# Attention with a mixture of experts: row sums inverted through DRAM, and the last 64 keys' halves multiplied at once

## The edit

The inverse sums of the four full chunks are written to a small tensor in DRAM, and read back broadcast to the 64 partitions of each head into rows in SBUF (two buffers, by the parity of the pair); VectorE multiplies them from there. GpSimd's widening copy and the four transposes of each pair are gone. For the last chunk of keys, which holds 64 keys, the 128 rows of the transposed probabilities hold the 64 keys twice: V is laid out with these keys twice, GpSimd writes the scaled tail of the probabilities twice side by side for the tail queries, and VectorE puts the lo half into the first 64 partitions of the hi tile, so that one product takes the place of two. At the start TensorE multiplies a tile of zeros before the identity and the masks are there, and three times more after the first scores. Diff, cut to its core:

```diff
...
+        warm_up, top = place("warm_up", [P, P], F32R, top)
...
         inv_sum, top = place("inv_sum", [P, CHUNKS, 2], F32, top)
-        inv_wide, top = place("inv_wide", [P, FULL, 2, D], F32, top)
+        inv_rows = [None] * 2
+        for r in range(2):
+            inv_rows[r], top = place(f"inv_rows{r}", [P, FULL * P], F32, top)
         x_moved, top = place("x_moved", [P, S], F32, top)
...
+        inv_d = nc.dram_tensor("inv_d", (2, FULL, 2, P), F32, kind="Internal").ap()
...
+        last_probs, top = place("last_probs", [P, P], F32, top)
...
-        inv_wide_ready = sem("inv_wide_ready")
-        inv_spread = sem("inv_spread")
+        inv_kept = sem("inv_kept")
+        inv_spread = [sem(f"inv_spread{r}") for r in range(2)]
...
+            def spread_inverse(p):
+                r = p % 2
+                sp.wait_ge(inv_ready, p + 1)
+                sp.dma_start(inv_d[r].rearrange("c h p -> p (c h)"), inv_sum[:, 0:FULL, :].rearrange("p c h -> p (c h)"),
+                             allow_slow_non_contiguous=True).then_inc(inv_kept, 16)
+                wait(sp, x_scaled, p - 1)
+                sp.wait_ge(inv_kept, 16 * (p + 1))
+                for h in range(2):
+                    sp.dma_start(inv_rows[r][h * D:(h + 1) * D, :].rearrange("p (c q) -> p c q", q=P),
+                                 inv_d[r, :, h, :].partition_broadcast(D)).then_inc(inv_spread[r], 16)
             def load_w1(s):
...
             load_qk(2)
+            spread_inverse(0)
             for p in range(2, PAIRS):
                 if p + 1 < PAIRS:
                     load_qk(p + 1)
                 load_v(p)
+                spread_inverse(p - 1)
...
+            spread_inverse(PAIRS - 1)
...
-            nc.gpsimd.memset(prob_sum[:, FULL, 1, 0:1], 1.0)
-            nc.gpsimd.memset(probs[FULL][:, :, :], 0.0).then_inc(zeroed, 1)
+            nc.gpsimd.memset(prob_sum[:, FULL, 1, 0:1], 1.0).then_inc(zeroed, 1)
             def sum_gates():
...
-                nc.gpsimd.tensor_scalar(probs[FULL][:, 0, 0:S], probs[FULL][:, 0, 0:S], inv_sum[:, FULL, 0:1], 1.0,
-                                        ALU.mult, ALU.mult).then_inc(tail_scaled, 1)
-            def widen_inverse(p):
-                pool.wait_ge(inv_ready, p + 1)
-                wait(pool, inv_spread, p)
-                nc.gpsimd.tensor_copy(inv_wide[:, :, :, :],
-                                      inv_sum[:, 0:FULL, :].unsqueeze(3).to_broadcast([P, FULL, 2, D])).then_inc(inv_wide_ready, 1)
+                nc.gpsimd.tensor_scalar(probs[FULL][:, 0, 0:FULL * P], probs[FULL][:, 0, 0:FULL * P], inv_sum[:, FULL, 0:1], 1.0,
+                                        ALU.mult, ALU.mult)
+                nc.gpsimd.tensor_scalar(last_probs.rearrange("p (n w) -> p n w", n=2),
+                                        probs[FULL][:, 0, FULL * P:S].unsqueeze(1).to_broadcast([P, 2, TAIL]),
+                                        inv_sum[:, FULL, 0:1], 1.0, ALU.mult, ALU.mult).then_inc(tail_scaled, 1)
...
-                if 0 < t < PAIRS:
-                    widen_inverse(t - 1)
                 if t > 0:
                     scale_tail(t - 1)
                 if t > 2:
                     x_lo_of(t - 3)
                 if t == PAIRS:
-                    widen_inverse(t - 1)
...
-                wait(dve, inv_wide_ready, p)
+                wait(dve, inv_kept, 16 * p)
                 wait(dve, tail_scaled, p)
                 nc.vector.reciprocal(inv_sum[:, :, :], sum_eps[:, :, :]).then_inc(inv_ready, 1)
             def transposed_lo(p, c, n):
                 dve.wait_ge(t_hi[n], CHUNKS * p + c + 1)
                 src, dst = t_probs(n, c, pT_lo)
-                nc.vector.tensor_tensor(dst, src, t_probs(n, c, pT_hi)[1].bitcast(F32),
-                                        ALU.subtract).then_inc(t_drained[n], 1)
+                hi = t_probs(n, c, pT_hi)[1]
+                if c == FULL and n == 1:
+                    nc.vector.tensor_tensor(hi[0:TAIL, 1], src[0:TAIL, 1], hi[0:TAIL, 1].bitcast(F32), ALU.subtract)
+                    src, dst, hi = src[:, 0], dst[:, 0], hi[:, 0]
+                nc.vector.tensor_tensor(dst, src, hi.bitcast(F32), ALU.subtract).then_inc(t_drained[n], 1)
...
-                dve.wait_ge(inv_spread, p + 1)
+                dve.wait_ge(inv_spread[p % 2], 32 * (p // 2 + 1))
                 for n in range(3):
                     dve.wait_ge(x_added[n], len(heads_of_part[n]) * (p + 1))
-                nc.vector.tensor_tensor(x_sum[:, p % 2, 0:FULL * P], banks[:, INV_BANK, :], x_sum[:, p % 2, 0:FULL * P],
+                nc.vector.tensor_tensor(x_sum[:, p % 2, 0:FULL * P], inv_rows[p % 2][:, :], x_sum[:, p % 2, 0:FULL * P],
                                         ALU.mult).then_inc(x_scaled, 1)
...
+            nc.vector.memset(warm_up[:, :].bitcast(F32), 0.0).then_inc(warm_ready, 1)
...
-                    last = nc.tensor.transpose(banks[:, T_BANK[n], (j - first) * P:(j - first + 1) * P],
-                                               probs[c][:, h, j * P:(j + 1) * P], ident[:, :])
+                    keys = probs[c][:, h, j * P:(j + 1) * P] if j < FULL else last_probs[:, :]
+                    last = nc.tensor.transpose(banks[:, T_BANK[n], (j - first) * P:(j - first + 1) * P], keys, ident[:, :])
                 last.then_inc(t_filled[n], 1)
...
-                    wait(pe, x_scaled, p)
+                    wait(pe, x_added[1], p)
...
-                    for b in (pT_lo, pT_hi):
+                    for b in (pT_lo, pT_hi) if j < FULL else (pT_hi,):
                         last = nc.tensor.matmul(banks[:, X_BANK[n], words + start - lo:words + hi - lo],
                                                 v_split[p % 2][:, h, j, :], p_moving(b, n, h, j),
                                                 start=j == 0 and b is pT_lo, stop=j == blocks - 1 and b is pT_hi)
                 last.then_inc(x_done[n], 1)
-            def spread_inverse(p):
-                pe.wait_ge(inv_wide_ready, p + 1)
-                pe.wait_ge(x_added[1], p + 1)
-                for c in range(FULL):
-                    sums = inv_wide[:, c, :, :].rearrange("p h d -> p (h d)")
-                    last = nc.tensor.transpose(banks[:, INV_BANK, c * P:(c + 1) * P], sums, ident[:, :])
-                last.then_inc(inv_spread, 1)
...
             def keep_warm(n):
                 for _ in range(n):
-                    nc.tensor.transpose(banks[:, T_BANK[0], 0:P], ident[:, :], ident[:, :])
+                    nc.tensor.matmul(banks[:, X_BANK[0], 0:P], warm_up[:, :], warm_up[:, :], start=True, stop=True)
+            pe.wait_ge(warm_ready, 1)
+            keep_warm(15)
...
             pe.wait_ge(ident_ready, 1)
             pe.wait_ge(mask_ready, 4)
-            keep_warm(12)
...
-                now, before, earlier = t < PAIRS, t > 0, t > 1
+                now, before = t < PAIRS, t > 0
                 if now:
                     scores(t, 0)
                     scores(t, 1)
+                    if t == 0:
+                        keep_warm(3)
                 else:
                     first_up(0, (0, 1))
...
                 if not now:
                     first_up(0, (2,))
-                if earlier:
-                    spread_inverse(t - 2)
                 if before:
...
-            spread_inverse(PAIRS - 1)
...
+    vb[:, :, s:] = vb[:, :, 2 * s - chunks * P:s]
...
```

More of the change, by code:

```diff
@@ L166, in block_attention_moe @@
         X_BANK = (6, 7, 6)
-        INV_BANK = 7
         LAST = 2
@@ L180, in block_attention_moe @@
         PLAIN_BANK = [P_BANK[p] for p in PLAIN_IN]
+        warm_ready = sem("warm_ready")
         zeroed = sem("zeroed")
```

## The computation

```python
scores = scale * np.matmul(q, k.transpose(0, 1, 3, 2))
scores = np.where(block_i >= block_j, scores, -1000000000.0)
scores = scores - np.max(scores, axis=-1, keepdims=True)
attn = np.exp(scores)
attn = attn / (np.sum(attn, axis=-1, keepdims=True) + 1e-09)
x = np.matmul(attn, v)             # then (B, S, H * D) -> (2304, 512)

p = domain_probs / (domain_probs.sum(-1, keepdims=True) + 1e-09)
for e in range(E):                 # E = 4, w1: 512 x 1024, w2: 1024 x 512
    h = np.maximum(x @ w1[e], 0.0)
    out += p[:, e:e + 1] * (h @ w2[e])
```

## The kernel as it stood

| | |
|---|---|
| time, median of 3 runs | 967.35 us (965.87 to 968.08) |
| profiled execution, its own time | 967.25 us |
| profiled execution, span of the instructions | 965.4 us |
| TensorE matmul busy (PE) | 953.7 us, 99% |
| TensorE weight load busy (PEld) | 852.8 us, 88% |
| VectorE busy (DVE) | 754.4 us, 78% |
| ScalarE busy (ACT) | 504.5 us, 52% |
| GpSimd busy (POOL) | 165.5 us, 17% |
| chain of waits: TensorE, ScalarE, VectorE, issue | 82%, 8%, 5%, 4% |
| one pair in the steady part, between two of the output scalings | 100.42 us to 112.20 us: 11.78 us |

### One profiled run, no edit

One profiled execution on the slowest core, in us unless ns is written; L12 is line 12 of the kernel. 1 busy time (PEld: TensorE's weight loads), 2 busy tenths in 40 slices (PEclk: granted clock), 3 DMA queues, 4 the chain that ended last, 5 costly groups with the idle time before them and its releaser, 6 DMA issues.

```text
span 965.4 us, 16482 instructions
## 1 busy us (share of the span) xinstructions
PE 953.7 (99%) x6332; PEld 852.8 (88%) x6332; DVE 754.4 (78%) x1267; ACT 504.5 (52%) x937; POOL 165.5 (17%) x210
## 2 busy tenths in 40 slices
PE   8999999999999999999999999999999999999998
PEld 6888888889999999999989999899999999999997
DVE  6999999999999998667667866666786666677765
ACT  7999999965454544434433443443443334344543
POOL 7788888810000000000000000000000000000000
PEclk9999999999999999999999999999999999999999
DMA  3343334138566667776656677665667766565752
GB/s 107 84 130 84 92 86 148 23 122 266 181 201 207 205 192 248 246 233 201 216 192 197 207 251 224 208 215 181 202 209 229 227 205 214 178 205 190 235 198 88
DMA packets 71582, 176.79 MB, mean 183 GB/s; under 512 B 27088, under 2 KB 28624, under 8 KB 71504
## 3 DMA queue, kind: packets, MB, share of 16 engines
q1 hardware_dynamic: 71504, 175.73, 57.7%
HBM read 154.18 MB, written 21.53 MB: 182 GB/s over the span
## 4 chain that ended last, share of the span: by engine, by line
PE 82%; ACT 8%; DVE 5%; issue 4%; DMA 0%; SPq 0%; DVEq 0%
PE banks L1126 41%; PE banks L1266 33%; PE banks L1227 5%; ACT probs L606 4%; ACT x_moved L617 2%; DVE pT_lo L780 2%; ACT pT_hi L612 2%; PE banks L1086 1%; DVE neg_max L760 1%; DVE x_sum L798 1%; DVE x_sum L790 1%; PE banks L1107 1%; PE banks L1067 0%; DMA qk_raw<-qk 0%; PE banks L1069 0%
## 5 line engine op out<-in xcount | busy, mean ns | idle before, releaser
L659 ACT CAST h_hi<-h_sum 128x512 fp32r<-128x512 f32 (+2 forms) x224 | 145.9, 652 | 363.2 <-DVE h_sum L864 231.0
L1266 PE MATMUL banks<-w_hi,h_hi 128*128 128x256 f32 x896 | 253.6, 283 | 0.0
L1266 PE MATMUL banks<-w_lo,h_hi 128*128 128x256 f32 x896 | 253.5, 283 | 0.0
L1266 PE MATMUL banks<-w_hi,h_lo 128*128 128x256 f32 x896 | 253.0, 282 | 0.0
L1126 PE MATMUL banks<-x_lo,w_hi 128*128 128x512 f32 (+1 forms) x640 | 237.6, 371 | 0.1
L1126 PE MATMUL banks<-x_hi,w_lo 128*128 128x512 f32 (+1 forms) x640 | 237.0, 370 | 0.0
L1126 PE MATMUL banks<-x_hi,w_hi 128*128 128x512 f32 (+1 forms) x640 | 235.5, 368 | 0.0
L864 DVE SCALAR_TENSOR_TENSOR h_sum<-banks,gate 128x512 f32<-128x512 f32 (+1 forms) x160 | 101.9, 637 | 136.3 <-PE banks L1126 136.2
L1266 PEld LDWEIGHTS banks<-w_hi,h_lo 128*128 128x128 f32 x896 | 171.5, 191 | 5.2 <-issue 0.2
L1266 PEld LDWEIGHTS banks<-w_lo,h_hi 128*128 128x128 f32 x896 | 171.5, 191 | 4.9
L1266 PEld LDWEIGHTS banks<-w_hi,h_hi 128*128 128x128 f32 x896 | 171.5, 191 | 0.0
(11 more groups left out here) (100 smaller groups left out, 1233.3 us busy)
## 6 DMA issues: line engine op xcount, KB each, us to landing
w_raw<-w SPq DMA_DIRECT2D x131, 512.0 KB, 3.7
w_hi<-sums_d SPq DMA_DIRECT2D x48, 512.0 KB, 5.8
w_lo<-sums_d SPq DMA_DIRECT2D x48, 512.0 KB, 6.6
w_late<-w SPq DMA_DIRECT2D x29, 512.0 KB, 4.4
qk_raw<-qk SPq DMA_DIRECT2D x15, 608.0 KB, 3.8
sums_d<-w_hi SPq DMA_DIRECT2D x16, 512.0 KB, 5.7
sums_d<-w_lo SPq DMA_DIRECT2D x16, 512.0 KB, 6.8
v_raw<-v SPq DMA_DIRECT2D x32, 160.0 KB, 2.9
```

What stands on the lines that cost most here:

```text
L659: nc.scalar.copy(h_hi[r][:, first:end, 0:half], h_sum[r][:, first:end, 0:half]).then_inc(h_hi_done, 1)
L1266: last = nc.tensor.matmul(banks[:, P_BANK[p], words], x[r][:, a, tokens], y[r][:, w, :], start=i == 0 and t == 0 and m == 0, stop=i == STA ...
```

## Measured

Change in run time: +4.1%.

The kernel after the change took 1006.45 us, the median of 5 runs (1003.32 to 1009.28), beside 967.35 us before: a ratio of 1.0408, with a 95% interval of 1.0388 to 1.0427. The prediction was 965.0 us.

A forecast was written before the change was run, and what follows sets the result against it. The prediction took attention as bound by one pair's loop through ScalarE, VectorE and TensorE, 11.78 us. Gains of 0.7 (steady pairs), 1.1 (last turn) and 0.6 us (start) summed to 2.4 us: 965.0 us, range 960.5 to 968.3.

The forecast's parts named there:

- DRAM round trip: Attention, between a pair's reciprocal and its scaling: store and read have over one pair's time and are hidden; no cost.
- strongest way to a slower kernel: Attention: VectorE's added instruction not absorbed, 16 times 0.13 us, and start and end give nothing: 969.4 us.
- VectorE's extra instruction: Attention, each pair: one more small VectorE instruction, about 0.13 us, ahead of a wait of 0.29 us.
- 10.4 us of TensorE's work: Attention: four spreading transposes and two low-half tail products removed, 0.65 us in each of 16 pairs.
- steady turns: Attention, steady pairs: removed TensorE work filled a wait for VectorE's subtraction; credited 0.05 us each, 0.7 us.
- last turn: End of attention: TensorE, fed by the first up products, bounds the stage; two spreads and two tail products save 1.1 us.
- earlier filling: Start: filling TensorE earlier and between the first scores may raise its clock sooner, 0.6 us.
- forecast gain of 2.4 us: Whole kernel: 0.7 us steady pairs, 1.1 us last turn and 0.6 us start, giving 965.0 us.

## Looking back

### Why the prediction was wrong

**The main cause.** The change wrote the inverse sums to DRAM word by word, 1024 packets of 4 bytes for each pair of heads. From its issue until the read behind it could go out, that store took 8.2 us with nothing ahead of it and 10.25 us on the mean, in a pipeline that turned every 11.75 us; the turn grew to 14.07 us and the kernel from 967.35 to 1006.45 us. With the same 4 KB written in rows of 32 bytes, and all else as in the kernel after, the store took 1.5 us alone and 3.1 us on the mean, and the kernel 967.05 us beside 967.46 us for the kernel before on that chip. On the same chip the kernel before with the way through DRAM alone added took 1025.38 us, and the kernel after with that way alone taken out 967.99 us. The Trainium skill states in "DMA: Bandwidth & Descriptors", section "Rules for kernel authors", that a strided last dimension lowers to one descriptor per element and should be rearranged to be contiguous. The packet counts here agree: 96848 against 82512, a difference of 16 times 896.

**How the store becomes time.** One slow store holds up three places. SyncE waits for it (151.9 us in all) before it issues the reads, and the next q, k and v stand behind that wait in the same queue, so GpSimd waits 25.4 us for q and k. VectorE's reciprocal waits 13.5 us to overwrite the buffer that the store reads. The scaling waits for the rows. With SyncE's wait alone taken away (the reads took other words from DRAM) the kernel took 1005.09 us beside 1019.16 us for the kernel after on that chip: 14.1 of 51.9 us came back (27%). The rest stayed: in the stretch traced the store then took 13 to 15 us and the reciprocal had to wait for it, so that the chain of waits read store, reciprocal, store, and the load of q and k took 9.0 us to land instead of 5.4 us. So the wait in the queue isn't the cause by itself; the length of the store is, and with that one wait removed the next one closed. How the loss divides between the queue, the one buffer and the packets that slow the loads isn't shown, because that run changed all three. A second buffer for the inverse sums together with a queue that isn't held wasn't tried.

**The step that failed.** The prediction said that the DRAM round trip (store and read) has over one pair's time between the reciprocal and the scaling, and is hidden. It looked only at the last reader of the data, gave the round trip no duration, and so put its cost at nothing. Three things were missing. The round trip isn't short: from the store's issue at 85.39 us to the landing of the rows at 99.0 us it is 13.6 us, and counted from the reciprocal of that pair at 82.43 us, whose store stood behind other issues of SyncE, it is 16.6 us, more than the slack of some 15 us (reciprocal at 15.0 us, scaling at 29.8 us before). Its length is set by how the 4 KB are cut into packets, not by the bytes. And it blocks resources that have less slack than the data: the issuing queue, which has 3 us of other work in the turn, and the buffer of the reciprocal, which is needed again after one turn. No rival of the prediction priced any of these. Its strongest way to a slower kernel was VectorE's extra instruction, with 969.4 us, which lay outside even its own range up to 968.3 us. That instruction cost nothing that can be seen: without the way through DRAM but with it the kernel went from the first scaling to the last in 174.0 us, against 174.5 us before.

**What TensorE's lost work was worth.** The prediction said that 10.4 us of TensorE's work goes and that next to nothing of it counts in the steady turns, since the transposes that spread the inverse sums filled a wait for VectorE. The traces agree. In the kernel after with the store in rows of 32 bytes the time from the first scaling to the last was 208.4 - 34.7 = 173.7 us, against 174.5 us before: 0.8 us for 10.4 us of removed work, where 0.7 us were forecast for the steady part. Between 60 and 180 us TensorE's busy time fell there from 117.0 to 113.2 us, while ScalarE stayed at 112.2 us (112.7 before) and VectorE at 110.9 us (110.6 before), and TensorE's transposes waited 6.2 us for VectorE's subtractions instead of 1.3 us. These are single executions, so the 0.8 us show that the gain is small and not its size.

**The end.** The prediction gave 1.1 us to the last turn, taken as bound by TensorE. From the last reciprocal to the last scaling it took 12.9 us in that same kernel, 13.1 us before, and 13.3 us without the way through DRAM. The removed work was worth 0.2 us there at most, so the last turn wasn't bound by TensorE as assumed.

**The start.** The prediction gave 0.6 us to the earlier filling, the products of zeros that keep TensorE busy until its data is there. They took 422 ns, as slow as the transposes before (419 ns); the first two score products of 384 columns took 0.69 us together in both kernels. The first reciprocal came at 15.0 us before, at 15.3 us in the kernel without the way through DRAM, and at 14.6 and 15.0 us in two measurements of the kernel after. Nothing there is gained beyond the scatter. Nor did the forecast gain of 2.4 us come where the slow store was gone: 967.05 us with the store in rows of 32 bytes and 967.99 us without DRAM, beside 967.46 us.

**The clock.** The granted clock of the kernel after falls to 0.71 between 204 and 216 us, where TensorE is busy for only 6.97 of 12 us and waits for late data. Windows of the kernel after (length, busy time and count of each engine, granted clock, DMA share, GB/s):

```profile
192.00:204.00 12.00, 10.60 (x86) 8.62 (x85) 10.57 (x23) 10.36 (x32) 6.32 (x9) 1.00 0.79 234
204.00:216.00 12.00, 6.97 (x46) 5.62 (x45) 5.14 (x10) 5.04 (x17) 9.36 (x12) 0.71 0.27 50
216.00:228.00 12.00, 11.84 (x65) 10.12 (x65) 8.68 (x21) 9.05 (x25) 7.52 (x9) 0.72 0.22 24
```

A mean of 0.71 mixes the levels of 2.4 and 1.2 GHz. It goes with the waits: with the store in rows of 32 bytes the mean clock of the whole kernel was 0.999, after 0.981 in the kernel after. What the low level added to the last turns wasn't measured apart.

### What to carry to other kernels

Count the pieces of a DMA before its bytes: a 4 KB store whose last dimension is strided took longer than the 608 KB load of q and k in the same kernel (10.25 us on the mean against a median of 5.3 us), and the same store in rows of 32 bytes took 3.1 us. When data goes through DRAM inside a pipeline, compare its landing time with the turn at every place that it holds, which are the issuing queue behind its wait and the source buffer as well as the reader, not only with the slack of the reader. And look for what work taken from an engine was filling: here 10.4 us of TensorE's time were worth about 0.8 us, in a stage in which ScalarE and VectorE were busy for over 90% of the time.

### What the runs showed that was not expected

- From 128 to 1024 packets on one chip, the store with nothing ahead of it went from 1.49 to 10.10 us. If the packets are spread evenly over the 16 DMA engines, that is 56 more for each, and the estimate is (10.10 - 1.49) / 56 = 0.15 us for a 4-byte packet. Number and size of the packets changed together, so they aren't told apart.
- The page's share of busy DMA time didn't show it: 58.0% after, 59.8% with the store in rows of 32 bytes. The chain and the waits did.
- The same program took 1006.45 us in one measurement and 1019.16 us in another, probably on another chip, while the kernel before took 967.35 and 967.24 us beside them; the lone store took 8.24 and 9.65 us. The kernel with the slow store showed a difference between measurements that the one bound by its engines didn't.
- The start varies from execution to execution. The profiled one with the store in rows of 32 bytes (971.44 us, above its median of 967.05 us) had its first scaling at 34.7 us, and the one without the way through DRAM (970.13 us) at 33.0 us, instead of 29.8 us before; in both, six transposes at 14.5 us took 1.51 us instead of 0.85 us. Both kernels have the early zeros, but the kernel before reached 972.78 us too, in a run without a trace, so whether the zeros have a part in it isn't shown. The loss and gain of the turns are therefore read from scaling to scaling.
